# A second feed-forward layer taken apart: its first product for all units, its hidden blocks through DRAM, then its second product as seven block products in 256-column chunks

**Profiler page.** How to read it: one execution, slowest core, us unless ns; L and a number is a source line. 1 busy time by engine, 2 the same in 40 slices (tenths; PEclk the granted TensorE clock), 3 DMA queues, 4 the chain that set the end, 5 groups by cost and what they waited for, 6 DMA issues and landing times.

```text
span 903.3 us, 15642 instructions
## 1 busy us (share of the span) xinstructions
PE 888.2 (98%) x6068; PEld 790.6 (88%) x6068; DVE 580.8 (64%) x732; ACT 408.7 (45%) x675; POOL 220.2 (24%) x223
## 2 busy tenths in 40 slices
PE   8999999999799999999999999999999999999998
PEld 7878888787689999999999998889888988988897
DVE  5655555555576676666656688777787676666652
ACT  4544454445434344334433473444444444634333
POOL 0100000002452326232543215331161313113100
PEclk9999999999999999999999999999999999999999
DMA  7444534534331114111421243121314122141201
GB/s 233 138 134 128 163 93 141 158 106 159 94 121 62 37 52 180 48 47 48 161 73 48 70 152 128 62 79 48 140 71 155 55 65 75 48 149 61 70 24 70
DMA packets 62023, 89.19 MB, mean 99 GB/s; under 512 B 29840, under 2 KB 40464, under 8 KB 61200
## 3 DMA queue, kind: packets, MB, share of 16 engines
q1 hardware_dynamic: 61968, 88.45, 30.0%
HBM read 74.13 MB, written 14.30 MB: 98 GB/s over the span
## 4 chain that ended last, share of the span: by engine, by line
PE 49%; DVE 1%; ACT 0%; issue 0%; DVEq 0%; ACTq 0%
PE banks L884 24%; PE banks L935 22%; PE banks L913 3%; DVE wc L205 0%; DVE pg L1112 0%; DVE wprod_lo L1126 0%; DVE c L1138 0%; ACT wc L199 0%; DVE c L1103 0%; ACT stage L1023 0%; DVEq L1102 0%; ACTq L982 0%
## 5 line engine op out<-in xcount | busy, mean ns | idle before, releaser
L884 PE MATMUL banks<-xc,wc 128*128 128x384 f32 x2016 | 404.0, 337 | 5.6 <-ACT s L983 4.3
L884 PEld LDWEIGHTS banks<-xc,wc 128*128 128x128 f32 x2016 | 351.6, 188 | 31.1 <-DVE xc L258 4.7
L983 ACT COPY s<-banks 128x384 f32<-128x384 f32 x144 | 69.3, 481 | 250.2 <-PE banks L884 250.1
L174 POOL TENSOR_TENSOR w_raw<-w_raw 128x256 f32<-128x256 f32 x48 | 37.4, 780 | 450.3 <-DMA w_raw<-in_w_units 450.3
L1103 DVE TENSOR_TENSOR c<-s,banks 128x384 f32<-128x384 f32 x144 | 79.4, 552 | 103.2 <-PE banks L884 64.5
L205 DVE TENSOR_TENSOR wc<-w_raw,wc 128x1024 fp32r<-128x1024 f32 x96 | 116.1, 1217 | 18.0 <-ACT wc L199 17.8
L1112 DVE TENSOR_TENSOR pg<-c,pg 128x384 fp32r<-128x384 f32 x120 | 91.9, 770 | 53.7 <-ACT pg L990 53.3
L935 PE MATMUL banks<-wprod_hi,pg 128*128 128x512 f32 x432 | 113.2, 393 | 0.0
L935 PE MATMUL banks<-wprod_lo,pg 128*128 128x512 f32 x432 | 112.4, 393 | 0.0
L913 PE MATMUL banks<-pg,wprod_hi 128*128 128x256 f32 (+1 forms) x384 | 104.3, 338 | 1.9 <-DVE pg L1112 1.8
L990 ACT CAST pg<-c 128x384 fp32r<-128x384 f32 x120 | 61.8, 515 | 87.2 <-DVE c L1132 48.0
(11 more groups left out here) (67 smaller groups left out, 958.8 us busy)
## 6 DMA issues: line engine op xcount, KB each, us to landing
w_raw<-in_w_units SPq DMA_DIRECT2D x48, 384.0 KB, 3.6
wo_raw<-in_w_out SPq DMA_DIRECT2D x24, 512.0 KB, 3.5
w_raw<-in_w_units SPq DMA_DIRECT2D x48, 128.0 KB, 3.9
k_raw<-in_kT SPq DMA_DIRECT2D x16, 320.0 KB, 3.5
q_raw<-in_qT SPq DMA_DIRECT2D x16, 320.0 KB, 4.0
stage<-r_dram SPq DMA_DIRECT2D x32, 144.0 KB, 3.0
x_raw_dram<-stage SPq DMA_DIRECT2D x16, 288.0 KB, 3.3
x_raw<-x_raw_dram SPq DMA_DIRECT2D x3, 1536.0 KB, 6.6
```

The costliest lines, as they stand in the source:

```text
L884: last = pe.matmul(bank, ff.wc[u % 2][:, w, i, k * P:(k + 1) * P], x[:, a, k, :], start=(i in (P1, P2, P5) and t == 0 and k == 0), stop=(t ...
L983: act.copy(out[:, :], y_bank).then_inc(copied, 1)
```

**Timings so far.**

| | before |
|---|---|
| time, median of 3 (us) | 901.01 (899.12 to 902.58) |
| span of the profiled execution (us) | 903.3 |
| PE busy | 888.2 us, 98% |
| PEld busy | 790.6 us, 88% |
| DVE, ACT, POOL busy | 580.8, 408.7, 220.2 us |
| PE busy in 600 to 900 us, by stretches 600:700, 700:800, 800:890 | 99.15, 100.00, 90.00 us |
| granted TensorE clock there | 1.00 |
| DVE and ACT busy in 700:800 | 68.60, 48.05 us |
| HBM read, written | 74.13 MB, 14.30 MB |
| matmuls | 6068 |

**Computes.**

```python
# x: (2304, 512), the attention's output; float32 throughout
x = moe(x, w1, w2, w3, w_out)         # a = x@w1 (512x1024), b = x@w2; ((a*b) @ w3) @ w_out -> (2304, 512)
h = x @ w_in                          # second layer, 512 x 2048
r = np.maximum(h, 0.0)
g = r * r
out = g @ w_out2                      # 2048 x 512
```

**Change tried.** The first layer is kept, in its own loop. The second layer becomes two stages.

Stage one (`hidden`) does the first product of all 24 units. Three units are interleaved (`hidden_order`), each with its own pair of the 8 PSUM banks. The prepared weights of all 8 units stay in SBUF (`wq`), so that they are prepared once and not for each super-block. Relu and square are applied to each 128 x 384 block, and each block goes to DRAM (`g_dram`), in runs of 128 tokens.

Stage two (`output`) takes 256 tokens (two times 128) at a time, 9 such groups (`q`), each in 4 chunks of the hidden layer. A chunk is read back from DRAM, summed on GpSimd and split on ScalarE and VectorE, as weights were before, and multiplied as a 2 x 2 block product with seven block products: 42 matmuls of 256 columns, with the prepared second weights (which overwrite `wq`). ScalarE and VectorE combine the seven PSUM blocks of a group, and the rows are stored.

```diff
+def hidden_order():
+
+
+    order = [(0, k) for k in range(COMBOS)]
+    for r in range(1, PHASE + 2):
+        order += [(v, k) for v, k in ((r, 0), (r - 2, 5), (r - 1, 3), (r, 1), (r - 2, 6), (r - 1, 4), (r, 2))
+                  if 1 <= v < PHASE]
+    return order
+
+
+ORDER = hidden_order()
+DONE = {at: n + 1 for n, at in enumerate(ORDER)}
...
-            def wo_split_hi(u):
-                act.wait_ge(wo_loaded, 16 * (u - PHASE + 1))
-                if u > PHASE + 1:
-                    second_read(u - 2)
-                act.copy(wo[u % 2][:, HI, :], wo_raw[:, :]).then_inc(wo_hi, 1)
...
-            def o_piece(u, m):
-
-                s, j = divmod(u, UNITS)
-                c, m = divmod(m, 6)
-                f, t = divmod(m, 3)
-                if m == 0:
-                    if c == 0:
-                        pe.wait_ge(wo_lo, u - PHASE + 1)
-                        pe.wait_ge(pg_lo, pieces_before(u) + 3)
-                    if c == 3:
-                        pe.wait_ge(pg_lo, pieces_before(u) + 4)
-                    if j == 0:
-                        pe.wait_ge(acc_copied, 6 * (s - 1) + c + 1)
-                a, w = TERMS[t]
-                last = pe.matmul(acc[c], pg[u % 2][:, a, f, c * P:(c + 1) * P],
-                                 wo[u % 2][:, w, f * D_MODEL:(f + 1) * D_MODEL],
-                                 start=(j == 0 and m == 0), stop=(j == UNITS - 1 and m == 5), skip_group_check=True)
-                if j == UNITS - 1 and m == 5:
-                    last.then_inc(acc_done, 1)
-                elif c == 5 and m == 5:
-                    last.then_inc(sec_done, 1)
-
             def second(u, first, last):
...
-            for u in range(1, NU):
+            for u in range(1, PHASE):
                 for i in range(COMBOS):
                     product(u, i)
                     fill(u, i)
-            second(NU - 2, o_cuts[5], o_cuts[7])
-            second(NU - 1, 0, o_cuts[7])
+
+            def rest(i):
+
+                fill(PHASE, i)
+                if i == COMBOS - 1:
+                    second(PHASE - 1, y_cuts[5], y_cuts[7])
+
+            return rest
 
...
+    def piece_free(eng, v, c):
+        if v > 1:
+            eng.wait_ge(hid.stored[c][v % 2], 16 * (v // 2))
+        elif v == 1:
+            eng.wait_ge(ff.acc_done, 6 * SUPERS)
+
+    def sync(sp, store_last, load_part):
+        def store(v, c):
+            s, j = divmod(v, UNITS)
+            sp.wait_ge(hid.made[c], v + 1)
+            sp.dma_start(g_dram[3 * s:3 * s + 3, j // 2, :, c, j % 2, :].rearrange("q p t -> p q t"),
+                         piece(v, c).rearrange("p (q t) -> p q t", q=3)).then_inc(hid.stored[c][v % 2], 16)
...
+            if k == P1:
+                if v == 0:
+                    pe.wait_ge(ff.pg_raw, 2 * PHASE - 1)
+                elif v < 4:
+                    pe.wait_ge(ff.acc_copied, 6 * (SUPERS - 1) + 2 * v)
                 else:
-                    square(u, c22_done, u + 1, c22)
-                    part_lo(u, 2, c22, 1, 1)
-                    square(u, r21_done, u - PHASE + 1, r21)
-                    add(u, c12, s2_copied, P3, c12_done)
-                    square(u, c12_done, u + 1, c12)
-            last_lo(NU - 1)
-
-        return sync, gpsimd, tensor, vector, scalar
+                    pe.wait_ge(hid.c21_copied, v - 3)
+            elif k == P2:
+                if v == 0:
+                    pe.wait_ge(ff.c12_done, PHASE)
+                elif v >= 4:
+                    pe.wait_ge(hid.c12_summed, v - 3)
+            elif k == P6:
+                pe.wait_ge(hid.s1_copied, v + 1)
+            elif k == P5:
+                pe.wait_ge(hid.c11_summed, v + 1)
+            elif k == P7:
+                pe.wait_ge(hid.s2_copied, v + 1)
+            elif k == P4:
+                pe.wait_ge(hid.s3_copied, v + 1)
+            else:
+                pe.wait_ge(hid.c22_summed, v + 1)
+            bank = z_bank(v) if k in (P2, P5, P3) else y_bank(v)
+            x = x_slot(ff, SUPERS + s, k)
+            for t, (w, a) in enumerate(TERMS):
+                for i in range(2):
+                    last = pe.matmul(bank, ff.wq[j][:, w, k, i * P:(i + 1) * P], x[:, a, i, :],
+                                     start=(k in (P1, P2, P5) and t == 0 and i == 0), stop=(t == 2 and i == 1),
+                                     skip_group_check=True)
+            last.then_inc(ff.hid_done, 1)
+
+        for v, k in ORDER:
+            product(v, k)
+            if v == 0:
+                rest(k)
+            if (v, k) == (PHASE - 1, P7):
+                out_product(0, P1)
+            if (v, k) == (PHASE - 1, P4):
+                out_product(0, P2)
+                out_product(0, P6)
...
+        def last_block(v):
+
+            act.wait_ge(ff.hid_done, DONE[v, P4])
+            piece_free(act, v, C21)
+            act.activation(piece(v, C21), y_bank(v), ACT.Relu).then_inc(hid.c21_copied, 1)
+            act.wait_ge(hid.c21_copied, v + 1)
+            act.activation(piece(v, C21), piece(v, C21), ACT.Square).then_inc(hid.made[C21], 1)
...
+        def block(v, k, c, copied, s, summed):
+
+            dve.wait_ge(copied, v + 1)
+            dve.wait_ge(ff.hid_done, DONE[v, k])
+            piece_free(dve, v, c)
+            dve.tensor_tensor(piece(v, c), s[:, :], z_bank(v), ALU.add).then_inc(summed, 1)
+            dve.wait_ge(summed, v + 1)
+            dve.scalar_tensor_tensor(piece(v, c), piece(v, c), 0.0, piece(v, c), ALU.max, ALU.mult)\
+               .then_inc(hid.made[c], 1)
...
+    def acc(q, i):
+        at = q % 2 * 2048 + i * W_COLS
+        return banks[:, at // 512, at % 512:at % 512 + W_COLS]
...
+    def load_part(sp, e):
+        q, c = divmod(e, 4)
+        if e == 0:
+            sp.wait_ge(ff.xc_lo, COMBOS * 2 * SUPERS)
+        elif e == 2:
+            sp.wait_ge(ff.hid_done, DONE[PHASE - 1, P6])
+        elif e > 2:
+            sp.wait_ge(parts.lo, 2 * (e - 2))
+        for stored in hid.stored:
+            for i in range(2):
+                sp.wait_ge(stored[i], 16 * (4 * (q // 3) + c + 1))
+        raw, src = parts.raw[e % 3], g_dram[q, c].rearrange("p s e t -> p (s e t)")
+        sp.dma_start(raw[:, 0:3 * W_COLS], src[:, 0:3 * W_COLS]).then_inc(parts.loaded[e % 3], 16)
+        sp.dma_start(raw[:, 6 * W_COLS:7 * W_COLS], src[:, 3 * W_COLS:4 * W_COLS]).then_inc(parts.loaded[e % 3], 16)
+
+    def part_sums(pool, e):
+        a21, a11, a12, s2, s1, s3, a22, s4 = raw_slots(e)
+        pool.wait_ge(parts.loaded[e % 3], 32 * (e // 3 + 1))
+        pool.tensor_tensor(s1, a21, a22, ALU.add).then_inc(parts.s1_made, 1)
+        pool.wait_ge(parts.s1_made, e + 1)
+        pool.tensor_tensor(s2, s1, a11, ALU.subtract).then_inc(parts.s2_made, 1)
+        pool.tensor_tensor(s3, a11, a21, ALU.subtract)
+        pool.wait_ge(parts.s2_made, e + 1)
+        pool.tensor_tensor(s4, a12, s2, ALU.subtract).then_inc(parts.s4_made, 1)
...
+    def product(pe, e, i):
+        q, c = divmod(e, 4)
+        if q == 0 and i in (P1, P7):
+            pe.wait_ge(ff.wc_lo, 2 * (PREP_OUT + 2 * c + 1) + (1 if i == P1 else 2))
+        if i in (P1, P7):
+            pe.wait_ge(parts.lo, 2 * e + (1 if i == P1 else 2))
+        if c == 0 and i == P1:
+            if q == 0:
+                pe.wait_ge(hid.c21_copied, PHASE - 2)
+                pe.wait_ge(hid.c12_summed, PHASE - 2)
+            elif q == 1:
+                pe.wait_ge(hid.c21_copied, PHASE)
+                pe.wait_ge(hid.c12_summed, PHASE)
+            else:
+                pe.wait_ge(parts.out_made, 4 * (q - 1))
+        for k in range(2):
+            for t, (a, w) in enumerate(TERMS):
+                last = pe.matmul(acc(q, i), parts.ops[e % 3][:, a, i, k * P:(k + 1) * P], ff.wq[2 * c + k][:, w, i, :],
+                                 start=(c == 0 and k == 0 and t == 0 and i % 2 == 0),
+                                 stop=(c == 3 and k == 1 and t == 2), skip_group_check=True)
+        if c == 3:
+            last.then_inc(parts.out_done, 1)
+        elif i == COMBOS - 1:
+            last.then_inc(parts.read, 1)
+
+    def tensor(pe):
+        for i in range(P5, COMBOS):
+            product(pe, 0, i)
+        for e in range(1, 4 * NQ):
+            for i in range(COMBOS):
+                product(pe, e, i)
+
+    def scalar(act):
+        for e in range(3, 4 * NQ):
+            part_hi(act, e, 0)
+            part_hi(act, e, 1)
+            if e % 4 == 1 and e > 4:
+                first_sum(act, e // 4 - 1)
+        first_sum(act, NQ - 1)
...
+    def blocks(dve, q):
+        s, b = divmod(q, 3)
+        u1, u2, u3, u4 = (t[:, 0:W_COLS] for t in (hid.s2[1], hid.s1, hid.s3, hid.s2[0]))
+        if q < 2:
+            for stored in hid.stored:
+                dve.wait_ge(stored[q], 16 * PHASE // 2)
+        else:
+            dve.wait_ge(parts.out_stored[q % 2], 32 * (q // 2))
+        o1, o2 = o_rows(q, 0), o_rows(q, 1)
+        dve.wait_ge(parts.u1_made, q + 1)
```

(74 more changed lines are left out.)

586 lines of the change are left out of this document (409 added, 177 removed).

**Estimate beforehand.** The prediction took TensorE to bound the second layer, busy in practically all of 600 to 890 us. From 901 us it took off 22 for the second product and added 2 for waits: 881 us, range 873 to 895.

**After the run.** Change in run time: +0.73%.

The kernel after takes 908.14 us (median of 5 runs, 907.46 to 912.02), the kernel before beside it 902.57 us (5 runs, 899.12 to 903.50). The ratio is 1.0073, with a 95% interval of 1.005 to 1.0095: slower by 0.7%. The prediction was 881 us, with a range of 873 to 895.

What follows compares the result with a forecast made beforehand.

Steps and rivals of the forecast that it cites:

- The second product gets cheaper by 22 us: Second layer, TensorE: 864 matmuls of 512 columns, 200 us, become 1512 of 256 columns at 0.118 us, 178 us.
- Waits at the two seams: Last unit of layer one, and reuse of the weights' buffers for stage two: 1 to 3 us of TensorE waits allowed.
- One reason given for few waits: Five other block products, some 5 us, lie between one and its unit's next, against about 1 us for pick-up and add.
- GpSimd needs 4.0 to 4.5 us for a chunk: Stage two: four sums fit under TensorE's 5.0 us; a lesser way to slower was 5.5 us a chunk, about 899 us.
- The strongest way to slower: Stage one: 1536 packets of 512 bytes fill 6.7 of a unit's 7.3 us; pacing at 8.5 us costs 29, ending at 910.
- The tail stays as it is: End of the kernel: the tail stays much as before, with no term in the sum.

**Why the prediction was wrong.**

The change was forecast at 881 us and took 908.1 us against 902.6 us before. The mechanism of the gain was right and nearly of its size; what was put against it, 2 us of waits, was far too small: they cost 23 us. The main cause is one store per group of rows that held back chunk loads in SyncE's queue: with it issued two loads later and nothing else changed, the kernel took 894.77 us, 13.4 us less.

1. *The second product gets cheaper by 22 us.* Mostly right. The 864 matmuls of 512 columns at 0.232 us (200.4 us) became 1512 of 256 columns at 0.120 us (181.4 us), 19.0 us. The forecast had 0.118 us from a few narrow ones between wider ones; 36 in a row took 4.32 us. That is 3 us of the miss. In the kernel before, two halves in place of each wide matmul cost 6.7 us for 1728 narrow ones, the same price. Weight loads as many as that did not hold TensorE up.

2. *Waits at the two seams, before the second layer and between its two stages, cost 1 to 3 us, and nothing else is given back.* This is the step that failed, above all in that it put the waits within stage two at nothing. Waits of TensorE, with what they did to the clock, cost 23 us by the trace: 18.2 us listed, 1.9 us under modelled ends, 2.8 us in two stretches behind waits of 3.4 and 2.7 us. At the start of the first the granted clock was 0.50, the level of 1.2 GHz, for 3 us. One reason given for few waits did hold: with three units interleaved, five block products lie between one and the next that depends on it in the same bank (the forecast said: the next of its unit, where it is two), and in stage one TensorE waited nowhere before 683 us.

3. *The larger part of these waits, 13.4 us, was a place in a queue, which the forecast did not have.* It is more than the whole loss. SyncE issues its DMAs in the order of the program. The store of a group's rows stood ahead of two chunk loads whose buffers were free already, and the store waited for the end of the group's last block product and for VectorE's adds. The loads then came in a burst, and GpSimd's sums, ScalarE's and VectorE's splits had no lead left. With the store issued two loads later and nothing else changed, the kernel took 894.77 us, beside 903.10 us for the kernel before: from 0.7% slower to 1.1% faster, and no wait in stage two after the start. The kernel after was timed beside other runs of the kernel before (902.57 us); by the ratios to the kernel before the step is 16 us, by the waits that went (11.3 us, 1.2 us under modelled ends, 1.4 us of clock) it is 14 us. The forecast looked at what each engine has to do in a chunk and not at what each queue holds back.

4. *GpSimd needs 4.0 to 4.5 us for a chunk, close but under 5.0.* Right as a number (4.5 us), wrong in what follows from it. Sums of 4.5 us in each 5.0 us give a lead of only 0.5 us for each chunk, so that a late load is not made good within the group. And at the change from stage one to stage two it has the sums of two sets of weights as well, and is late. It also starts late there: it was idle for 4.88 us until chunk 2 landed, whose load had stood behind four stores for about 4.9 us; what issuing that load earlier would give was not measured. With those sums, and the ones of all chunks from the fourth on, cut to an eighth of their width the kernel took 890.45 us, 4.3 us less than with the later store alone: so much do these sums cost, with what they do to VectorE's splits (1.37 us each, 1.01 us beside the short sums). Four other ways round it gained nothing: a chunk's split before a weight's (912.21 us with the store in its old place), one sum in four moved to VectorE (896.47), another order of copies and splits at the end of stage one (894.73), the weights put off to behind the sixth chunk (897.88).

5. *The strongest way to slower was the DMA, with 512-byte packets at 70 ns each.* It did not happen. The DMA share in stage one was 0.49 to 0.60 until 697 us, where this way would have had it near 1; only at the change of stages, 697 to 702 us, was it 0.94. Runs of 1536 bytes in place of 512 (which mix up the tokens) lowered the share and left the ratio at 1.0070 (1.0073 with the short ones). The mean price of a packet taken from the whole kernel was the wrong one for these.

6. *The tail stays as it is.* 1.0 us longer: 4.0 us from the end of the last matmul to the end of the span, 3.0 us before.

The gain of 19.0 us against these costs, with 1.0 us of waits that the kernel before had, gives 3.9 us of the 5.4 us by which the second layer grew between the two traces. Without any waits the forecast would still have been missed: with the chunks from the fourth on neither loaded nor summed nor split (which leaves out part of the computation) the kernel took 893.38 us, and less the 7.2 us that its last waits and the lower clock cost, 886 us remain by estimate. The 3 us of step 1, the 1.0 us of step 6 and the 2.1 us by which the kernel before was slower beside that run (903.10 for the 901.01 that the forecast started from) are about the rest.

Left open: the two waits of 1.3 us at the end of stage one, for ScalarE's copies. The second came behind a cast of weights that waited for GpSimd; another order moved some casts behind the copies and left others in front, and the waits stayed. Also open is why the periodic wait was 2.7 and 2.8 us in some groups, 0.9 to 1.5 us in most and absent in one.

**What to carry to other kernels.**

When a stage is fed by loads through the same queue as the stores of its results, see for each store how long it waits and which loads stand behind it that could go; here, putting the store two loads later was worth 13 to 16 us. If every engine is under its limit in a stage, ask also how much lead an engine has when the stage begins, since one that needs nine tenths of TensorE's time for the same piece makes up a delay only slowly. Before work is put off or handed to a neighbour engine, look at what that engine and the loads then do: here both versions gained nothing.

**What the runs showed of the hardware.**

- A GpSimd `tensor_tensor` of 128x32 float32 took 0.26 us alone and 1.31 us beside a split on VectorE; of 128x256, 0.74 us alone and up to 1.8 us beside VectorE's splits. The split of 128x768 on VectorE took 1.37 us beside full sums and 1.01 us beside short ones.
- Matmuls of 256 columns with a weight load each follow each other at 0.120 us for a whole stage (1512 of them) where nothing is waited for, though a weight load is shown with 0.19 us.
- After idle stretches of 3.43 and 2.69 us the next 42 matmuls took 1.4 us longer, with a granted clock of 0.50 in the first 3 us; after an idle stretch of 2.81 us at 809 us they did not. In the kernel with 1536-byte runs the 42 matmuls after only 1.78 us took 6.75 us, at a granted clock of 0.64 in their first 3 us, and those after 3.08 us took 5.29 us. The length of the idle stretch alone does not settle it.
- The DMA packets grew from 61968 to 105120, while the time they took grew from 0.300 x 16 x 903.3 = 4336 us to 0.384 x 16 x 905.7 = 5565 us: 28 ns for each packet more, though the mean before was 70 ns. This is a net figure, since loads of weights went as the hidden blocks came; it is not the price of a 512-byte packet.
